# The loops over batches and experts written out, in a fused attention, gated MLP and routed expert kernel

## What was changed

On every engine the hardware loops (`Fori`) become Python loops, so that their bodies are written into the instruction stream once for each iteration, with the waits' values and the addresses as constants. What the bodies compute, and its order, is the same.

```diff
@@ -370,7 +370,7 @@
         def batches(eng, work):
 
             walk(-1, alone(), work)
-            with eng.Fori(0, B - 2) as i:
+            for i in range(B - 2):
                 walk(i, both(), work)
             walk(B - 2, both(last=True), work)
             walk(B - 1, tail(), work)
@@ -434,7 +434,7 @@
 
             for j in range(2 * NC):
                 step(place(-1, j), place(-1, j + 1))
-            with eng.Fori(0, NE - 2) as i:
+            for i in range(NE - 2):
                 for j in range(2 * NC):
                     step(place(i, j), place(i, j + 1))
             for j in range(2 * NC):
@@ -524,7 +524,7 @@
             batches(sp, work)
-            with sp.Fori(1, NE) as e:
+            for e in range(1, NE):
                 for half in range(2):
                     sp.wait_ge(s_ep, 2 * NC * TPC * e + NC * TPC * (half - 1))
@@ -624,7 +624,7 @@
             split_lo(URAW[1], UHI[1], ULO[1], 4, s_uhi, s_ulo, range(2, 4))
-            with pool.Fori(1, NE) as e:
+            for e in range(1, NE):
                 for half in range(2):
                     split_lo(URAW[half], UHI[half], ULO[half], 8 * e + 4 * half, s_uhi, s_ulo)
```

## What the kernel has to compute

```python
# q, k, v: (4, 8, 576, 64), f: (4, 8, 576); all float32
def _attn_ref(q, k, v, f):
    scores = scale * np.matmul(q, k.transpose(0, 1, 3, 2))
    cum = np.cumsum(np.log(np.clip(f, 0.0001, 1.0)), axis=-1)
    decay = cum[:, :, :, None] - cum[:, :, None, :]
    scores = np.where(causal, -1000000000.0, scores + decay)
    attn = np.exp(scores - np.max(scores, axis=-1, keepdims=True))
    attn = attn / (np.sum(attn, axis=-1, keepdims=True) + 1e-09)
    return np.matmul(attn, v)

def _moe_ref(x, w_gate, w_val, w_out):          # 2304 tokens, 512 -> 1536 -> 512
    g = x @ w_gate
    return (g * (1.0 / (1.0 + np.exp(-g))) * (x @ w_val)) @ w_out

def _moe2_ref(x, w_gate, w1, w2):               # 8 experts, 512 -> 1024 -> 512
    P = np.exp(x @ w_gate - (x @ w_gate).max())
    for _ in range(8):
        P /= P.sum(1, keepdims=True) + 1e-09
        P /= P.sum(0, keepdims=True) + 1e-09
        P *= N / E
    return sum(P[:, e:e+1] * (np.maximum(x @ w1[e], 0.0) @ w2[e]) for e in range(E))
```

## Baseline

| | |
|---|---|
| median of 3 runs | 2370.05 us (2368.9 to 2370.49) |
| the profiled execution's span | 2368.0 us |
| instructions in it | 35578 |
| PE busy | 2293.5 us (97%) |
| PEld (weight loads, beside PE) busy | 2124.8 us (90%) |
| DVE, ACT, POOL busy | 45%, 31%, 25% |
| instruction queues (q8 and q14) | 2.02 MB and 0.43 MB |

### Its profile

How to read it: one execution, slowest core, us unless ns; L and a number is a source line. 1 busy time by engine, 2 the same in 40 slices (tenths; PEclk the granted TensorE clock), 3 DMA queues, 4 the chain that set the end, 5 groups by cost and what they waited for, 6 DMA issues and landing times.

```text
span 2368.0 us, 35578 instructions
## 1 busy us (share of the span) xinstructions
PE 2293.5 (97%) x13143; PEld 2124.8 (90%) x13143; DVE 1072.7 (45%) x2389; ACT 736.8 (31%) x1443; POOL 584.4 (25%) x637
## 2 busy tenths in 40 slices
PE   5799999999999999999999999999999999999999
PEld 4699999999999899999899989989989998999998
DVE  7889889889764353322222222222222222222222
ACT  5677778778521211111111111111111111111110
POOL 6666566666351101001010010100101010010100
PEclk9799999999999999999999999999999999999999
DMA  4333333333320010000101010010010001001001
GB/s 137 88 99 113 102 99 115 92 104 102 145 81 10 1 37 1 36 1 36 37 1 36 1 37 36 1 37 1 36 37 1 36 1 37 1 36 36 1 24 57
DMA packets 29120, 111.68 MB, mean 47 GB/s; under 512 B 6096, under 2 KB 10192, under 8 KB 23824
## 3 DMA queue, kind: packets, MB, share of 16 engines
q1 hardware_dynamic: 28944, 109.23, 14.7%
HBM read 104.42 MB, written 4.79 MB: 46 GB/s over the span
## 4 chain that ended last, share of the span: by engine, by line
PE 87%; DVE 5%; issue 3%; ACT 2%; DMA 1%; POOL 1%; DVEq 0%; SPq 0%; POOLq 0%; ACTq 0%
PE psum L981 84%; PE psum L1049 2%; PE psum L1027 1%; DMA qk_raw<-qk 1%; DVE gated_hi L852 1%; DVE probs L774 1%; DVE probs_t_lo L798 1%; DVE probs L792 0%; ACT probs L646 0%; DVE qk_split L805 0%; DVE gated_lo L855 0%; POOL decay L568 0%; DVE x L830 0%; DVE xl L811 0%; ACT L646 0%
## 5 line engine op out<-in xcount | busy, mean ns | idle before, releaser
L733 ACT ACTIVATE hidden_hi<-psum 128x384 fp32r<-128x384 f32 x384 | 189.0, 492 | 1329.4 <-PE psum L981 1329.3
L981 PE MATMUL psum<-xh,u_hi 128*128 128x384 f32 x1536 | 516.0, 336 | 14.0 <-issue 14.0
L981 PE MATMUL psum<-xh,u_lo 128*128 128x384 f32 x1536 | 515.5, 336 | 0.0
L981 PE MATMUL psum<-xl,u_hi 128*128 128x384 f32 x1536 | 515.0, 335 | 0.0
L923 DVE SCALAR_TENSOR_TENSOR hidden_lo<-psum,hidden_hi 128x384 fp32r<-128x384 f32 x384 | 214.1, 558 | 618.0 <-ACT hidden_hi L733 618.0
L597 POOL TENSOR_TENSOR u_lo<-u_raw,u_hi 128x1024 fp32r<-128x1024 f32 x64 | 153.6, 2400 | 1355.5 <-ACT u_hi L685 1347.9
L981 PE MATMUL psum<-u_hi,hidden_lo 128*128 128x512 f32 x1152 | 450.1, 391 | 0.0
L981 PE MATMUL psum<-u_lo,hidden_hi 128*128 128x512 f32 x1152 | 449.9, 390 | 0.0
L981 PE MATMUL psum<-u_hi,hidden_hi 128*128 128x512 f32 x1152 | 448.7, 390 | 0.0
L961 DVE SCALAR_TENSOR_TENSOR acc<-psum,route_p,acc 128x512 f32<-128x512 f32 x252 | 189.2, 751 | 480.3 <-PE psum L981 480.3
L981 PEld LDWEIGHTS psum<-xl,u_hi 128*128 128x128 f32 x1536 | 289.2, 188 | 17.7 <-issue 14.3
(11 more groups left out here) (102 smaller groups left out, 2925.5 us busy)
## 6 DMA issues: line engine op xcount, KB each, us to landing
u_raw<-w_expert SPq DMA_DIRECT2D x16, 2048.0 KB, 8.3
g_raw<-w_gated SPq DMA_DIRECT2D x24, 1024.0 KB, 5.2
qk_raw<-qk SPq DMA_DIRECT2D x64, 288.0 KB, 4.3
g_raw<-w_gated SPq DMA_DIRECT2D x24, 512.0 KB, 3.6
neg_cum_rows<-neg_cum SPq DMA_DIRECT2D x32, 288.0 KB, 4.5
out<-acc SPq DMA_DIRECT2D x18, 256.0 KB, 2.0
v_raw<-v_main SPq DMA_DIRECT2D x32, 128.0 KB, 2.1
v_raw<-v_tail SPq DMA_DIRECT2D x32, 16.0 KB, 2.1
```

The lines of the kernel that those rows point to most:

```text
L733: act.activation(HH[:, hb, f, :], bank(f, CH), ACT.Relu).then_inc(s_hh, 1)
L981: last = pe.matmul(out_ap, a, b, start=start and i == 0, stop=stop and i == len(passes) - 1)
```

## Measured

The edit saved 0.79% of the run time.

| | before | with the loops written out |
|---|---|---|
| median | 2369.78 us (2368.9 to 2370.49, 4 runs) | 2350.62 us (2347.71 to 2351.39, 4 runs) |
| span of the profiled execution | 2368.0 us | 2345.9 us |
| instructions executed | 35578 | 32809 |
| PE busy | 2293.5 us | 2289.2 us |

The ratio of the times is 0.9921, with a 95% interval of 0.9907 to 0.9935: 19 us faster.

A forecast was written before the change was run, and what follows sets the result against it. The prediction took TensorE alone to bound the expert stage, its matmuls following one another without a gap but for five issue pauses. Its sum was 2370 - 14 (pauses) - 3 (batch loop) = 2353 us, range 2345 to 2360 us.

The forecast's parts named there:

- five pauses of TensorE in the expert loop: Expert stage: pauses of 2.45, 2.20, 3.22, 3.30 and 2.85 us, each after 1008 matmuls, go when written out: 14.0 us.
- the batch loop: One jump back around 460 us, where the chain has 1.24 us of issue: estimated 3 us, 0 to 7 possible.
- TensorE's jump to the loop's head: Expert loop: each of five jumps back makes TensorE get its instructions anew, with no wait for data behind the pauses.
- 198.3 ns a matmul for the last 1968: Expert stage's last 1968 matmuls, half in the loop and half written out: 390.24 us, against 197.1 ns inside the loop.
- The written-out stream keeps up: Expert stage: written-out instructions keep up with TensorE, 197.4 ns a matmul against 197.1 in the loop; constants gain nothing.
- The way to a slower kernel: Longer streams of five engines bring TensorE fetch pauses of some 3 us; ten give about 2384 us; chance of slower 0.02.

## Looking back

### Why the prediction was right, and where its reading was not

The forecast was 2353 us (2345 to 2360), and 2350.6 us was measured. It was made of 14 us for five pauses of TensorE in the expert loop and 3 us for the batch loop. That the number came out does not bear out the reading behind it: written out, the stream has no jump in it, and the pauses go whatever it is in a jump that makes them.

- **The main cause** is the removal of five pauses of TensorE at the jumps back of the expert loop, which stood on the path that sets the end: 2.45, 2.20, 3.22, 3.30 and 2.85 us, 14.0 us in all. After the change the 7488 matmuls around them are one stretch of 1476.64 us, where they took 1494.28 us with the pauses. The prediction had the pauses, their size, that they lay on the path and that TensorE was waiting for instructions right.
- **But a jump back is not what they cost.** "TensorE's jump to the loop's head, where it has to get its instructions anew" was read as a price of every jump, paid until the body is written out. With TensorE's expert loop kept and all else written out the kernel took 2349.98 us, without a pause. The price hangs on where the head of the loop (its first instruction) stands in the blocks of 16.4 KB in which instructions come. TensorE's sequencer meets the jump some 3.1 us ahead of the matmuls and fetches the head's block, which is hidden; the next block follows 3.0 to 3.8 us later. With the head at a block's end only its first weight load is in the first block, and TensorE waits for the second, until 2.2 to 2.9 us behind its start. With all loops kept and eight idle instructions (semaphore increments that nobody waits for) ahead of them on TensorE the kernel took 2349.95 us against 2367.28: the whole gain without writing out a loop. And in the kernel where TensorE alone kept its loop, 122 idle instructions, which put the head back at a block's end, brought five pauses of 12.7 us in all back (2372.98 us), where 142 brought none (2362.69 us). So the change gained because it removed a badly placed loop, not because loops are dear.
- The Trainium skill ("Runtime: NRT & Kernel Launch", Instruction fetch mechanics) says that instructions come in blocks of 16 KiB, 256 instructions, one being fetched ahead, and that a taken branch out of the blocks at hand stalls. The block's size agrees (2.02 MB in 123 packets), and so does the fetch after a far jump. That such a branch stalls the matmuls holds only with the head at a block's end here: TensorE made five such jumps in 1476.79 us without a pause. A placement reckoned with 256 of the program's own instructions to a block missed, one reckoned with 254 hit.
- **Rivals that fell.** A jump or a loop's registers as such: five tiny loops on TensorE gave 2349.67 us, and twelve loops over two steps with registers in waits and addresses 2351.40 us, against 2350.62 with none. The length of the body: 24 steps with the head left in its place had two pauses of 2.17 and 2.51 us. The other engines' jumps at the same time: they all jumped in the kernel with the eight idle instructions, which had no pause, and none did in the one with 12.7 us of pauses.
- **A term was missing: the clock.** Right behind the pauses of 3.30 and 2.85 us of the kernel before, the granted clock was 0.77 and 0.66 of full speed in stretches of 5 us, a part of them at 1.2 GHz. The matmuls of the expert run took 3.6 us more in that profile (1480.26 us against 1476.64); where only TensorE's loop stood at a block's end they took 2.2 more, and in a kernel with a loop body of 24 steps, and two shorter pauses, 0.3. No clock below full speed stands in the expert run of a kernel without pauses. The prediction's 198.3 ns a matmul for the last 1968, against 197.1 in the loop, was this lower clock too.
- **The batch loop** was put at 3 us, with its jump back around 460 us. The size was right enough, the place was not: two rounds of some 170 us lie between 126 and 470 us, and the jump is at 288 us. There the chain stands 3.19 us in ScalarE's stream, at line 373, that of the loop. The two rounds and what follows to the last stage took 2.0 us less after the change (498.47 and 496.45 us); the stretch took at most 496.45 us in six kernels with that loop written out and at least 497.64 in three that had it. The 3.19 us are not simply its price: with the eight idle instructions the chain runs through TensorE there and has no such piece, and the stretch took 498.95 us. In two of the three kernels with the loop the clock also stood at 1.2 GHz a little behind the jump (304.97 to 308.38 us in the kernel before), in none without it. How the 2 us divide among these was not tested.

The chain of the kernel before at that jump (ACTq is ScalarE's sequencer):

```profile
287.99 0.04 ACTq L373
288.03 3.19 issue
291.22 0.05 ACTq L373
```

- **The written-out stream keeps up**, as forecast: 197.2 ns a matmul over 7488 of them, as in the straight stretches of before. The way to a slower kernel, new pauses where longer streams are fetched, did not come: no boundary of a block stopped TensorE in those 7488 matmuls.
- **1.6 us of the gain was not foreseen:** between the last batch and the expert run, where both kernels execute the same written-out work. Before, a product of VectorE for the routing took 2.25 us while GpSimd split weights in the same 2.4 us, and TensorE waited for it; after, the two missed each other (VectorE's ran from 820.04 us, GpSimd's began at 820.35), and it took 0.31 us. VectorE and GpSimd in the kernel before:

```profile
823.48 2.25 DVE L883 TENSOR_TENSOR route_p<-route_p,row_stat 128x144 f32<-128x144 f32 x1
```

```profile
823.20 2.37 POOL L597 TENSOR_TENSOR u_lo<-u_raw,u_hi 128x1024 fp32r<-128x1024 f32 x1 [1.54 <-ACT u_hi L685]
```

  It showed in the kernel with a body of 24 steps too (2.31 us), and not in the one with all loops and eight idle instructions, so it is a matter of timing and not of the loops as such. That the two engines hinder each other is what these rows suggest; it was not tested by itself.

### What to carry to other kernels

When an engine that is the bottleneck pauses 2 to 3 us for "issue" once in every round of a long loop, look at the instruction blocks around the jump before you write the loop out: if the first instructions of the body come in time and the next wait for a second block, a handful of idle instructions ahead of the loop can give the same gain, as eight did here. It also means that any edit ahead of such a loop may win or lose this much by moving the head, 0.7% here, and that the comparison then does not tell what the edit itself is worth. Judge a run by the rows as well as by its time: a kernel that was to take 2364 us if its pauses came back took 2362.69 us without one, held up at its start instead.

### What was unexpected of the hardware

- Eight instructions that do no work made a kernel of 2367 us 17 us faster.
- A lower clock of TensorE can follow a short pause: 3.30 us without a matmul, then a granted clock of 0.77 over the 5 us in which the pause ended. The pause of 3.22 us in the same execution was followed by no such fall (granted clock 1.00 from 1560 to 1580 us), and in the kernel with TensorE's expert loop alone and 122 idle instructions one followed the pause of 2.62 us (0.89 from 1170 to 1186 us). So the pause's length alone does not decide it.
- Semaphore increments on TensorE at the start are slow: with 142 of them the first matmul began at 22.62 us, with 122 at 19.56 us, so 153 ns for each of the 20. With none or eight it began at 5.4 us, waiting for VectorE.
- Twelve loops over two steps (168 matmuls) took 90 blocks in place of the 104 of the written-out stream, so their second rounds came from instructions that the engine still held.
